# First heads' grams in separate banks, first scaling on GpSimd, awake products tied to the solution, first values in two parts

### Which function is being tuned?

```python
k_n = k / (np.linalg.norm(k, axis=-1, keepdims=True) + 1e-06)
for t in range(S):
    y[:, :, t] = np.einsum('bhd,bhde->bhe', q[:, :, t], state)
    v_old = np.einsum('bhde,bhd->bhe', state, k_n[:, :, t])
    state = state + bt[:, :, :, None] * np.einsum('bhd,bhe->bhde', k_n[:, :, t], v[:, :, t] - v_old)
x = y.transpose(0, 2, 1, 3).reshape(B * S, H * D)          # 3072 x 384
x = ((x @ w1) * (x @ w2)) @ w3 @ w_out                     # 384 -> 1024 -> 1024 -> 384
logits = x @ phi                                           # 32 slots
slot_input = softmax(logits, 0).T @ x                      # per expert: 4 slots
slot_out[e] = np.maximum(slot_input[e] @ w1[e], 0) @ w2[e]
out = softmax(logits, 1) @ slot_out
```

### Which lines change?

The first block's grams of heads 0 to 5 stay in the banks pG, pA, pB and pT; those of heads 6 and 7 go to pK and pY. The masks (`first_keys`, on VectorE) and the copies to PT (on ScalarE) of six heads run on each bank, and one instruction each takes the last two heads of all steps. After the set-up VectorE turns the row of scale factors, and the solution is turned unscaled, with ones put on its diagonal by GpSimd. The scale factor goes onto the rows `R` for the first step, and onto `TM` for the other three steps, both on GpSimd. The awake products wait for the solution's links (11 and 5 from its end, and its end) instead of for the rows and the scaling. The first values' second half is issued behind w1 and w2, with a semaphore for each half.

```diff
@@ -40,6 +40,8 @@
 COLMAX_LINKS, ROWSM_LINKS = 4, 4
 INIT_MACC = 7
 KM_COPIES = 3
+AWAKE_AT = (11, 5, 0)
+EARLY = H - 2
 
 Y_BESIDE = (2, 5, 7, 9, 10, 11, 14, 17, 19, 21)
 
@@ -47,9 +49,9 @@
 SPREAD = {1: (2, 6, 4, 6, 4, 7, 2, 5), 2: (5, 4, 4, 5, 4, 4, 4, 6), 3: (5, 2, 8, 4, 4, 4, 4, 5), 4: (3, 4, 5, 6, 4, 7, 2, 5)}
 
 
-def landed(k):
-
-    return 80 * (k + 1)
+def landed(k, half):
+
+    return (16, 64)[half] * (k + 1)
 
 
 def x_left(t):
@@ -172,6 +174,7 @@
         small_slab = sb("small_slab", [128, (C // 2) ** 2 + 6 * C])
         prod_p = small_slab[:, 0:(C // 2) ** 2]
         sys_s = small_slab[:, (C // 2) ** 2:].rearrange("p (a b) -> p a b", a=6)
+        turned_scale = sb("turned_scale", [128, STEPS, H])
         nrm = [sb(f"nrm{i}", [128, STEPS, H]) for i in range(2)]
         TM = [sb(f"TM{i}", [128, STEPS * H, C]) for i in range(2)]
         PT = [sb(f"PT{i}", [128, STEPS, H, C]) for i in range(2)]
@@ -233,7 +236,7 @@
         diag_z = sem("diag_z")
         kq_in = [[sem(f"kq_in{p}{r}") for r in range(2)] for p in range(2)]
         kq_first = [sem(f"kq_first{i}") for i in range(H // 2)]
-        kv_in = [sem("kv_in0"), sem("kv_in1")]
+        kv_in = [[sem(f"kv_in{p}{half}") for half in range(2)] for p in range(2)]
         beta_in, phi_in, wot_in = sem("beta_in"), sem("phi_in"), sem("wot_in")
         w12_in = [sem("w1_in"), sem("w2_in")]
         w3t_in = [sem("w3t_in0"), sem("w3t_in1")]
@@ -248,6 +251,7 @@
         prep_link, pool_link = sem("prep_link"), sem("pool_link")
         nrm_done, vp_done, tm_done = sem("nrm_done"), sem("vp_done"), sem("tm_done")
         x_link = sem("x_link")
+        first_done, gs_part, pt_part, diag_one, beta_turned, r_part, tm_scaled = (sem(x) for x in ("first_done", "gs_part", "pt_part", "diag_one", "beta_turned", "r_part", "tm_scaled"))
         a_ps = sem("a_ps")
         xt_ps, xhi_done, xlo_done = sem("xt_ps"), sem("xhi_done"), sem("xlo_done")
         ab_ps, a_done, ab_done = sem("ab_ps"), sem("a_done"), sem("ab_done")
@@ -297,6 +301,10 @@
             return (KQ[p][64 * r:64 * r + D, :, 2 * q:2 * q + 2].rearrange("p x e c t -> p x (e c t)"),
                     kq[n, r].rearrange("d (x q f) -> d q x f", x=2, q=H // 2)[:, q])
 
+        def late_grams(c0):
+
+            return pKY.rearrange("p k (s h c) -> p (k s) h c", s=2, h=4)[:, :, 0:H - EARLY, c0:c0 + C]
+
         def up_bank(t, half, w):
 
             return (pKY[:, 0], pKY[:, 1])[w] if t == NT - 1 and half == 1 else (pA, pB)[w][:]
@@ -355,17 +363,17 @@
 
         @block.sync
         def _(sp):
-            def kv_pieces(n, p):
+            def kv_pieces(n, p, halves=(0, 1)):
 
                 src = kv[n].rearrange("p (a s f) -> p a s f", a=2, s=STEPS)
                 dst = KV[p].rearrange("p a s h d -> p a s (h d)")
                 half = STEPS // 2
-                sp.dma_start(dst[:, :, 0:half], src[:, :, 0:half]).then_inc(kv_in[p], 16)
-                for b in range(B):
-                    sp.dma_start(dst[quad(quarter(half, b)), :, half:], src[quad(b), :, half:]).then_inc(kv_in[p], 16)
-
-            def load_kv(n, p):
-                kv_pieces(n, p)
+                if 0 in halves:
+                    sp.dma_start(dst[:, :, 0:half], src[:, :, 0:half]).then_inc(kv_in[p][0], 16)
+                if 1 in halves:
+                    for b in range(B):
+                        sp.dma_start(dst[quad(quarter(half, b)), :, half:],
+                                     src[quad(b), :, half:]).then_inc(kv_in[p][1], 16)
 
             def load_w3t(i):
                 sp.dma_start(w3t_raw[i], w3t.rearrange("(c p) f -> p c f", p=128)[:, :, i * HF:(i + 1) * HF])\
@@ -384,11 +392,12 @@
             load_w3t(0)
             load_w3t(1)
             reload_kq(1, 1)
-            load_kv(0, 0)
+            kv_pieces(0, 0, (0,))
             sp.dma_start(w_raw[0], w1.rearrange("(c p) f -> p c f", p=128)).then_inc(w12_in[0], 16)
             sp.dma_start(w_raw[1], w2.rearrange("(c p) f -> p c f", p=128)).then_inc(w12_in[1], 16)
+            kv_pieces(0, 0, (1,))
             sp.wait_ge(part_ps, 2)
-            load_kv(1, 1)
+            kv_pieces(1, 1)
 
             def reload(n, p):
 
@@ -491,7 +500,9 @@
                 def values(s0, s1):
 
                     pool.wait_ge(nrm_done, n + 1)
-                    pool.wait_ge(kv_in[p], landed(k))
+                    for half in range(2):
+                        if s1 > 2 * half:
+                            pool.wait_ge(kv_in[p][half], landed(k, half))
                     v = KV[p][:, 1, s0:s1].rearrange("p a b d -> p (a b) d")
                     nr = nrm[p][:, s0:s1].rearrange("p a b -> p (a b)").unsqueeze(2)\
                         .broadcast_to([128, (s1 - s0) * H, D])
@@ -499,7 +510,21 @@
 
                 if is_first(n):
 
-                    pool.wait_ge(x_link, 2)
+                    pool.wait_ge(prep_link, X_LINK)
+                    nc.gpsimd.memset(X.rearrange("p i j -> p (i j)")[:, 0:C * C:C + 1], 1.0).then_inc(diag_one, 1)
+                    pool.wait_ge(nrm_done, 1)
+                    pool.wait_ge(kv_in[0][0], landed(0, 0))
+                    rows0 = R[:, 0].rearrange("p (h d) -> p h d", h=H)
+                    nc.gpsimd.tensor_tensor(rows0, KV[0][:, 1, 0], nrm[0][:, 0].unsqueeze(2).broadcast_to([128, H, D]),
+                                            ALU.mult).then_inc(r_part, 1)
+                    pool.wait_ge(r_part, 1)
+                    pool.wait_ge(beta_turned, 1)
+                    nc.gpsimd.tensor_tensor(rows0, rows0, turned_scale[:, 0].unsqueeze(2).broadcast_to([128, H, D]),
+                                            ALU.mult).then_inc(r_done, 1)
+                    pool.wait_ge(tm_done, 1)
+                    late = TM[0][:, H:]
+                    by = turned_scale[:, 1:].rearrange("p s h -> p (s h)").unsqueeze(2).broadcast_to([128, 3 * H, C])
+                    nc.gpsimd.tensor_tensor(late, late, by, ALU.mult).then_inc(tm_scaled, 1)
                     values(1, STEPS)
                     return
 
@@ -518,7 +543,7 @@
                     link(nc.gpsimd.tensor_tensor(dst, dst, pv, ALU.add))
                 if n == 1:
 
-                    pool.wait_ge(x_link, 2 * n + 2)
+                    pool.wait_ge(x_link, 2 * n)
                 values(1, STEPS)
 
             for n in range(NIT):
@@ -534,7 +559,7 @@
         def _(act):
             def gram_out(n, i, bank):
 
-                act.wait_ge(gram_done, n * STEPS + 2 * (i // 2 + 1))
+                act.wait_ge(gram_done, (n - 1) * STEPS + 2 * (i // 2 + 1))
                 s = GRAM_ORDER[i]
                 if i == 0:
                     act.wait_ge(*((prep_link, 1) if n == 1 else (tm_done, n)))
@@ -621,8 +646,15 @@
 
             for i in range(STEPS):
 
-                act.wait_ge(gs_done, i + 1)
-                pt_copy(0, i)
+                act.wait_ge(gs_part, i + 1)
+                nc.scalar.activation(PT[0][:, GRAM_ORDER[i], 0:EARLY],
+                                     first_gram[0][i][:].rearrange("p (h i) -> p h i", h=H)[:, 0:EARLY, C:2 * C],
+                                     ACT.Copy).then_inc(pt_part, 1)
+            act.wait_ge(gs_done, STEPS)
+            act.wait_ge(pt_part, STEPS)
+            nc.scalar.activation(PT[0][:, :, EARLY:],
+                                 late_grams(C),
+                                 ACT.Copy).then_inc(pt_raw, STEPS)
 
 
             def w_high(i):
@@ -749,14 +781,6 @@
         @block.vector
         def _(dve):
             def r_rows(g, p, s, n):
-                if g == 0:
-
-                    dve.wait_ge(nrm_done, 1)
-                    dve.wait_ge(kv_in[0], landed(0))
-                    nc.vector.tensor_tensor(R[:, 0].rearrange("p (h d) -> p h d", h=H), KV[0][:, 1, 0],
-                                            nrm[0][:, 0].unsqueeze(2).broadcast_to([128, H, D]),
-                                            ALU.mult).then_inc(r_done, 1)
-                    return
                 dve.wait_ge(ks_done, g)
                 if s <= 1:
                     dve.wait_ge(vp_done, 2 * n + s)
@@ -785,13 +809,22 @@
                                         upper[:].unsqueeze(1).broadcast_to([128, H, C]),
                                         ALU.mult).then_inc(pt_mask, 1)
 
-            def first_keys(i, bank):
-
-                dve.wait_ge(gram_done, 2 * (i // 2 + 1))
+            def first_keys(i):
+
+                dve.wait_ge(first_done, i // 2 + 1)
                 s = GRAM_ORDER[i]
-                nc.vector.tensor_tensor(Gs[:, :, s * H:(s + 1) * H].rearrange("p i h -> p h i"),
-                                        bank[:].rearrange("p (h i) -> p h i", h=H)[:, :, 0:C],
-                                        upto[:].unsqueeze(1).broadcast_to([128, H, C]), ALU.mult).then_inc(gs_done, 1)
+                nc.vector.tensor_tensor(Gs[:, :, s * H:s * H + EARLY].rearrange("p i h -> p h i"),
```

(64 more changed lines are left out.)

### What did one profiled run look like?

The page is one execution under the profiler, slowest core; times in us unless marked ns, Lnnn a source line. Parts: engine busy times, 40 slices in busy tenths (PEclk is TensorE's granted clock), DMA queues, the critical chain, the costliest instruction groups (busy, mean ns, idle before and its releaser), DMA issues.

```text
span 486.6 us, 21401 instructions
## 1 busy us (share of the span) xinstructions
PE 449.4 (92%) x9729; PEld 325.0 (67%) x9729; DVE 237.2 (49%) x499; ACT 226.7 (47%) x408; POOL 184.5 (38%) x329
## 2 busy tenths in 40 slices
PE   4575899999999999999999999999999999999992
PEld 3234458776878877788677777786877778754452
DVE  3899677443734448343575326555352332144123
ACT  1323546454555446555454655554555554324112
POOL 1001399820388602888017882158840000000000
PEclk9955899999999999999999999999999999999998
DMA  7999302440006500055000442000095045799939
GB/s 197 385 255 337 98 3 71 75 123 3 5 3 132 132 4 5 3 133 131 5 4 1 109 107 53 4 4 3 4 358 207 3 168 162 316 371 425 415 156 372
DMA packets 21178, 64.96 MB, mean 134 GB/s; under 512 B 2400, under 2 KB 3808, under 8 KB 20320
## 3 DMA queue, kind: packets, MB, share of 16 engines
q1 hardware_dynamic: 20384, 62.71, 39.8%
q10 hardware_dynamic: 704, 0.89, 0.8%
HBM read 58.87 MB, written 4.72 MB: 131 GB/s over the span
## 4 chain that ended last, share of the span: by engine, by line
PE 88%; DMA 5%; issue 2%; DVE 2%; SPq 1%; ACT 1%; DVEq 0%
PE pB L1235 20%; PE pA L1235 20%; PE pKY L1137 5%; DMA arena<-w3t_dram 5%; PE pKY L1152 4%; PE pD L1171 4%; PE pKY L1186 4%; PE pT L1267 3%; PE pG L1267 3%; PE pD L1275 3%; PE pKY L1548 2%; PE pT L1121 2%; PE pT L1198 2%; PE pA L1214 2%; PE pG L1121 1%
## 5 line engine op out<-in xcount | busy, mean ns | idle before, releaser
L777 DVE TENSOR_TENSOR arena<-a_sb,pB 128x512 f32<-128x512 f32 x41 | 28.2, 688 | 137.8 <-PE pB L1235 134.9
L517 POOL TENSOR_TENSOR small_slab<-prep_slab 128x30 f32<-128x30 f32 (+9 forms) x150 | 77.5, 517 | 47.0 <-DVE prep_slab L846 36.0
L518 POOL TENSOR_TENSOR prep_slab<-prep_slab,small_slab 128x30 f32<-128x30 f32 (+9 forms) x150 | 80.5, 536 | 11.8
L1235 PE MATMUL pB<-whi,xhi 128*128 128x512 f32 x135 | 55.6, 412 | 0.0
L1235 PE MATMUL pB<-whi,xlo 128*128 128x512 f32 x135 | 53.3, 395 | 0.0
L1235 PE MATMUL pB<-wlo,xhi 128*128 128x512 f32 x135 | 53.1, 394 | 0.0
L1235 PE MATMUL pA<-whi,xhi 128*128 128x512 f32 x135 | 50.6, 428 | 0.0
L556 ACT ACTIVATE step_slab<-pKY 32x384 f32<-32x384 f32 x88 | 42.4, 482 | 14.8 <-PE pKY L1186 13.0
L1235 PE MATMUL pA<-whi,xlo 128*128 128x512 f32 x135 | 46.6, 397 | 0.0
L1235 PE MATMUL pA<-wlo,xhi 128*128 128x512 f32 x135 | 46.6, 398 | 0.0
L584 ACT ACTIVATE a_sb<-pA 128x512 f32<-128x512 f32 x47 | 28.1, 598 | 21.4 <-PE pA L1235 18.9
(11 more groups left out here) (301 smaller groups left out, 891.9 us busy)
## 6 DMA issues: line engine op xcount, KB each, us to landing
arena<-e_dram SPq DMA_DIRECT2D x6, 1536.0 KB, 11.3
arena<-kq_dram SPq DMA_DIRECT2D x44, 192.0 KB, 5.8
arena<-kv_dram SPq DMA_DIRECT2D x6, 768.0 KB, 5.5
arena<-kv_dram SPq DMA_DIRECT2D x24, 192.0 KB, 6.0
late_w<-e_dram SPq DMA_DIRECT2D x3, 1536.0 KB, 7.8
arena<-w3t_dram SPq DMA_DIRECT2D x2, 2048.0 KB, 19.7
arena<-w_dram SPq DMA_DIRECT2D x1, 4096.0 KB, 14.0
out_dram<-late_w SPq DMA_DIRECT2D x6, 576.0 KB, 5.4
```

The lines of the kernel that those rows point to most:

```text
L517: link(nc.gpsimd.tensor_tensor(pv, a, x, ALU.mult))
L518: link(nc.gpsimd.tensor_tensor(dst, dst, pv, ALU.add))
L777: nc.vector.tensor_tensor(ab_tile(s, p)[:, half * HF:(half + 1) * HF], a_sb[:], up_bank(t, half, 1), ALU.mult).then_inc(ab_done, 1)
L1235: last = mm(up_bank(t, half, w), lhs[:, c * 128:(c + 1) * 128], rhs[:, w, c, fc], start=(k == 0), stop=(k == 3 * KC - 1))
```

### How long did it take before?

| what | before |
|---|---|
| median of 3 runs | 487.46 us (486.99 to 487.77) |
| the profiled execution's own time | 488.3 us |
| its span in the trace | 486.6 us |
| mean granted TensorE clock | 0.967 of full speed |
| busy share TensorE / VectorE / ScalarE / GpSimd | 92% / 49% / 47% / 38% |
| TensorE's share of the chain that ended last | 88% |

### What was expected?

The prediction took TensorE's chain, not VectorE's, to bound the start, so the 2.0 us taken off VectorE would gain almost nothing: 487.46 us less 0 to 0.5. It forecast 487.0 us, between 483.8 and 488.5.

### Faster or slower?

New time over old: 1.0144, so slower.

| what | before | after |
|---|---|---|
| median | 487.59 us (486.99 to 487.77, 4 runs) | 494.56 us (493.93 to 495.10, 4 runs) |
| ratio | | 1.0144, 95% interval 1.0115 to 1.0172 |
| span of the profiled execution | 486.6 us | 492.4 us (its own time 494.1 us) |
| granted clock | 0.967 | 0.973 |
| busy share TensorE / VectorE / ScalarE / GpSimd | 92 / 49 / 47 / 38% | 92 / 48 / 46 / 38% |

The account below looks back on a forecast made before the run.

Parts of the forecast that it names:

- the chain: 12 to 50 us: waits ending last run through TensorE, with the first solved rows at 49.93 us.
- about 2 us taken off VectorE's solution: Rows, scaling and diagonal leave VectorE, 2.0 us of chain; its turn was already ready 2.2 us before TensorE asks.
- The turn of the solution: On VectorE, in the first solution: should end near 45.3 us instead of 47.76.
- GpSimd's scaling: 768 elements on GpSimd, estimated at 2 us, wanted only by the second step at 65.88 us, off the chain.
- Its products for the first rows: GpSimd's two row products, wanted only by the second step at 65.88 us, so off the chain.
- TensorE's 5.05 us stop: TensorE stands in "issue" after 39.63 us, before the grams end at 46.06; left at 5.05 us.
- my sum: Whole kernel: 487.46 us less 0 to 0.5 us.
- my faster way: TensorE's stall ends earlier, solved rows start behind the turn: up to 4.6 us; faster by over 0.2% had 0.36.
- the strongest way to slower: Values' second half lands late, GpSimd waits, TensorE's stall grows: 489 us; slower by over 0.2% had 0.18.

Follow-up runs that it names:

- the fastest version: The whole change with the turned scale's tensor behind all others and the second block's values issued after the first step's output product, against the kernel before: 0.9947, then 0.9952.

### Why the time was 7 us over before and not the forecast 487.0

The main cause of the loss is the new order of the first values' transfers: it turned a stop of 0.43 us in TensorE's first solved rows into one of 3.85 us, with a long stretch at the lower clock behind it. With the old order put back alone the changed kernel took 488.00 us, 1.0020 (0.9996 to 1.0043) of the kernel before. The second cause is the place of one new tensor.

**What was right.** I said that TensorE, not VectorE, ended the chain, and that about 2 us taken off VectorE's solution would bring nothing. The turn of the solution ended 2.1 us earlier (45.68 against 47.76 us) and TensorE asked for it 1.7 us after that. GpSimd's scaling took 1.52 us and delayed nobody. Its products for the first rows are wanted by the first step, not only by the second as I wrote; they were done at 39.2 us, 8 us ahead, but two of VectorE's links took 0.86 us beside them instead of 0.35. With the two causes below taken out together the kernel took 486.87 us, ratio 0.9985 (0.9957 to 1.0014), so the intended part is worth nothing measurable, as forecast.

**The step that failed.** I left TensorE's 5.05 us stop as it was, because the change alters the order of the bytes and not their sum, and my sum had no term for the second stop, 0.43 us inside the first solved rows. The order mattered to both: the first stop ended 2.5 us earlier, as my faster way had supposed, and the second grew to 3.85 us and took it back. Put into the kernel before alone, the order costs 0.26% (0.03 to 0.50) in one set of runs and 0.40% (0.06 to 0.75) in another, 1.3 to 2 us. In the changed kernel it weighs more: with it 1.0085 (1.0054 to 1.0116), without it 1.0020 (0.9996 to 1.0043); and with the old addresses 1.0071 (1.0047 to 1.0096) against 0.9985 (0.9957 to 1.0014). That is 0.65 and 0.86%, 3 to 4 us, though from different sets of runs. A stop that grows stood in my prediction only as the strongest way to slower, for the first stop, and at 489 us.

**How the order costs.** TensorE has two stops in this phase (chain rows "issue"), one in the second block's grams and one after the 43rd product of the first solved rows. Both are taken to be waits for its own instructions, which come by DMA: each ends 1.4 to 1.5 us after a packet of code, and with six more products ahead of it the second stop stood behind the 37th. Either the new order makes the second packet late, or TensorE only comes earlier to the place; each holds in part. With w1 and w2 ahead of the values' second half the first ends earlier, at 42.13 instead of 44.68 us (at 42.12 with the order alone). The second packet doesn't follow: it began 2.3 to 2.5 us after the awake products had begun in nine traces with the old order, 4.3 to 5.4 us in seven with the new one, and 2.7 to 3.7 us in four with the new one and the second block's values sent later. In the old order w1 and w2 fill most of that time, in the new one the small transfers of the first and second blocks' values. Both keep all DMA engines busy, at 375 against 267 GB/s. From 40 to 50 us, the kernel before:

```profile
DMA packets 1031, 3.75 MB, mean 375 GB/s; under 512 B 53, under 2 KB 53, under 8 KB 1029
...
q8 instruction: 2, 0.03, 1.4%
```

and the changed kernel, whose packet at 48.8 us is the only one of code in the stretch (its last began at 39.6 us):

```profile
DMA packets 851, 2.67 MB, mean 267 GB/s; under 512 B 87, under 2 KB 87, under 8 KB 850
...
q8 instruction: 1, 0.02, 1.0%
```

(The Trainium skill, "DMA: Bandwidth & Descriptors", section "Queues, rings and completion order", says that each DMA engine takes turns between its queues a packet at a time. By that a code packet waits for the packet that an engine has in hand, not for all that is queued. The figures here agree with a wait that depends on the kind of transfers, but no run shows when a packet of code was asked for, or took the turns apart.) So TensorE came 2.5 us earlier to a place whose code came 0.9 us later, and stood there for 3.85 us. What the stop itself cost is the smaller part. It fell right ahead of the first step's dependent products, and the clock was at 1.2 GHz from 52.6 to 62.8 us, where it had been so from 55.1 to 58.5: of the 3.18 us by which the second step began later, 2.26 are instructions run at the lower clock. With the order alone the second step began 2.2 us later, and TensorE went on behind its stop no later than before (51.01 against 50.98 us). Six awake products instead of three kept TensorE busy over the stop, and the clock stayed up in both traces; but the times, 1.0045 (1.0025 to 1.0065) and 1.0089 (1.0062 to 1.0117), don't show the gain that the traces promise. With the second block's values sent later the new order isn't only harmless but the better one: 0.9947 (0.9926 to 0.9967) and 0.9952 (0.9926 to 0.9977) of the kernel before for the whole change, with xhi and xlo at their old place, and 0.9962 (0.9937 to 0.9987) for the two moves of transfers alone. With the old order the later values bring nothing (1.0006, 0.9983 to 1.0028).

**The step that was missing.** No term of my sum was for where tensors lie. The 128 bytes per partition of the new tensor moved xhi and xlo, the high and low parts of x and the stationary operands of the products with w1 and w2, and these products then followed each other after 233 ns on the mean instead of 230. Over 17 of the 24 steps that is 1.5 to 1.7 us, and those steps took 2 us longer in all (267.66 against 265.68 us). The kernel before with this tensor allocated and unused took 1.0042 (1.0012 to 1.0072) of its time, with 128 bytes ahead of xhi 1.0034 (1.0011 to 1.0057), with 256 bytes 1.0000 (0.9979 to 1.0021), and with 128 bytes behind xlo 1.0007 (0.9979 to 1.0035). In the kernel before this is as large as the order's price. In the changed kernel it is the smaller cause: with the old order 1.0020 against 0.9985 with the tensor moved back, with the new order 1.0085 against 1.0071, and both pairs of intervals overlap.

**What stays open.** The two causes come to 0.6 to 0.8% by the ratios of the kernel before with one of them added, and to 1.0% by the changed kernel with both taken out (1.0085 to 0.9985). The change as a whole cost 0.85% (0.54 to 1.16) on the chip of the experiments, which agrees, and 1.44% (1.15 to 1.72) in its first runs, which doesn't. So 2 to 4 of the 7 us have no cause shown. They may be the clock: in three traces the execution lost 2.5 to 4.1 us near 233 us, where the clock went down. In the trace of the kernel before with the unused tensor TensorE waited, at 228 to 236 us:

```profile
PE pG L1122 <- issue: 1.7, 1, 1.7
```

and the clock then went down for 3.4 us, and the distance to the kernel before grew by 2.5 us at that place. Which executions have such a stop wasn't found out. Nor is it shown why 128 bytes matter to xhi and xlo, or why the new order makes the packet late.

### What carries over to other kernels?

Where the profile says "issue" while the DMA engines are full, the engine may be waiting for its own code: look for the packets of the kind "instruction", and ask of every change in the order of transfers what stands in the queues when the next packet is wanted. Transfers that nobody needs yet belong behind that moment. Look also at what follows a stop of TensorE: here a chain of short dependent products ran at the lower clock behind it. A new tensor goes behind the ones that TensorE reads in its inner loop, or the old addresses are kept; a run with the tensor alone prices it.

### What did the hardware show that I had not expected?

- The price of a stop is mostly the clock behind it, and its length doesn't tell that price: 3.85 us of idle TensorE at 48 to 52 us were followed by 10.2 us at 1.2 GHz, and so were the 1.55 us with the order alone; 0.43 us in the kernel before by 3.4 us, 0.44 us in the fastest version and 0.82 us with six awake products by none.
- The spacing of products of 512 columns depends on the address of their stationary operand: 233 ns on the mean instead of 230 when it moved by 128 bytes, nothing when it moved by 256.
- All DMA engines were busy in both kernels at 40 to 50 us, at 375 GB/s in one and 267 in the other; the busy share doesn't tell the rate.
- Two links of VectorE's solution took 0.86 us instead of 0.35 while GpSimd multiplied the first rows. With the old order, where these rows came 2.2 us later, it was two later links (0.82 and 0.87 us instead of 0.32).
